# Retention stage: keys times values right behind the scores, and the state's sum ahead of the output

## The chip, the cores and the metric

The kernel runs on one core of a Trainium2 chip. The metric is device time in microseconds; three runs of the kernel before took 440.08, 441.63 and 442.58 us, median 441.63. Five engines work side by side, each through its own queue in program order, and wait for one another on semaphores: TensorE (PE), VectorE (DVE), ScalarE (ACT), GpSimd (POOL) and SyncE (SP, which here only issues transfers).

## The reference

Three layers follow one another. Only the first is touched; its output feeds a mixture of experts that picks one expert per token, and that feeds an attention of four experts of which each token mixes two.

```python
B, H, S, D = q.shape                      # 2, 8, 768, 64
gamma = 1.0 - 2.0 ** (-5.0 - np.arange(H))
for t in range(S):                        # retention
    state = gamma * state + outer(k[:, :, t], v[:, :, t])
    y[:, :, t] = D ** -0.5 * (q[:, :, t] @ state)
# experts: per token e = argmax(x @ w_gate), or the expert of the token before
# where sigmoid(x @ w_local) >= 0.5; out = p[e] * (relu(x @ w1[e]) @ w2[e])
# then: causal attention of 4 experts, each token takes its best 2
```

## The kernel before

**Blocks.** The 1536 tokens (2 sequences of 768) are cut into 12 blocks of 128 (NB = 12, C = 6 to a sequence). In each block the retention is computed as a product inside the block plus the contribution of a state carried from block to block. The last block of a sequence (5 and 11) computes no state, and the first (0 and 6) uses none.

**TensorE** does, per block i: `block_scores` (L1102, keys times queries, 16 matmuls in the trace, PSUM banks 0 and 1); `rows_and_gates` of block i-1 (L1144, the output turned into rows of tokens together with the gate's logits, banks 4 and 5); the routing's small work of earlier blocks (`turn_fresh`, L1156, and `turn_places`, L1165); `chunk_out`, which is `state_out` (L1110, queries times the state, in bank 3) and the block's own part (L1123, added in bank 3); and last `block_kv` (L1136, keys times values, bank 2), what the block adds to the state. `block_kv(i)` waits for the block's rows of keys (`keys_rows_in`) and for the state of the block before (`state_ready`), since that is made out of the same bank 2; that v_dec of its block is there it need not ask, because `chunk_out` in front of it has.

**ScalarE** does, per block i: a copy for the routing (`kept`, L550, in odd blocks from 3 on), the token rows of block i-1 (`token_rows`, L542, xrow; waits for `gates_ready`), the decayed values of block i+1 (`decay_values`, L521, eight instructions into v_dec, two buffers), and the decayed state (`decay_state`, L533, four instructions into state, two buffers), in this order.

**VectorE** does, per block i: `mask_scores` (L745, the scores masked into probs), `sum_gates` of block i-1 (L752, logits), the routing's choices and counts of earlier blocks (`fresh_choice`, `count_places`, `read_places`), `block_x` (L758, the block's output, decayed, into xT) and `block_state` (L765, what the block adds plus the state so far, into state_sum; not in blocks 0, 5, 6 and 11). In blocks 0 and 6 ScalarE makes the state straight from bank 2.

**SyncE** loads keys, queries and values two blocks ahead, in rings of three buffers (`load_turned`, `load_plain`); the loads of block i wait for `scores_done`, `y_done`, `v_ready` and `kv_done` of blocks i-3 (for the keys' rows of the state before last). **GpSimd** scatters the token rows of every two blocks to their experts' places in memory (L448) as soon as VectorE has the places (`read_places`).

Behind the stage: the last scatters land, the first tile of tokens is loaded, padding is written for the experts, the second tile is loaded, and then expert by expert the tiles run through w1 and w2 (L1224 to L1241). Nothing there is changed.

The order on each engine is the order of the loops in the code; nothing plans it anew.

Of the kernel before, what the change touches and what calls it, by code (L numbers as in the profile page):

```python
# [18 lines left out]
C = S // P  # L19
# [86 lines left out]
def build_kernel(nc, qT, kT, kR, vR, wgate, w1, w2, w2nd, wo, decay, small, out):  # L106
# [3 lines left out]
    with ExitStack() as ctx:  # L110
# [8 lines left out]
        def sem(name):  # L119
            return ctx.enter_context(nc.semaphore(name))  # L120
# [101 lines left out]
        v_ready, table_set = sem("v_ready"), sem("table_set")  # L222
# [45 lines left out]
        def r_col(c):  # L268
            return route_i[0:1, bass.ds(c, 1)]

        closing = {z - 1: g for g, (_, z) in enumerate(GROUPS)}

        def states_before(i):

            return i // C * (C - 1) + min(i % C, C - 1)
# [28 lines left out]
        def half_rows(par):  # L304
            return slice(par * HD, (par + 1) * HD)
# [435 lines left out]
        def _(dve):  # L741
            def mask_scores(i):
                dve.wait_ge(scores_done, i + 1)
                dve.wait_ge(y_done, i)
                dve.tensor_tensor(probs[:, :, :], bank[:, 0:2, :].rearrange("p a (h t) -> p (a h) t", t=P),  # L745
                                  lead[:, L_CAUSAL:L_CAUSAL + P].unsqueeze(1).to_broadcast([P, H, P]),
                                  ALU.mult).then_inc(probs_ready, 1)

            def sum_gates(j):
                dve.wait_ge(xrow_done, j + 1)  # L750
                parts = bank[:, 4:6, :].rearrange("p a (c n) -> p (a c) n", n=2 * P)[:, :, P:RW]
                dve.reduce_sum(logits[:, j, :], parts.rearrange("p c n -> p n c"), AX.X).then_inc(gates_ready, 1)  # L752

            def block_x(i):
                dve.wait_ge(y_done, i + 1)
                if i >= 2:
                    dve.wait_ge(xrow_done, i - 1)
                dve.tensor_tensor(xT[:, i % 2, :], bank[:, 3, :], ydec[:, :], ALU.mult).then_inc(xT_ready, 1)  # L758

            def block_state(i):  # L760
                n = states_before(i) + 1
                grown = bank[:, 2, 0:HP * HD].rearrange("p (a e) -> p a e", e=HD)
                dve.wait_ge(kv_done, n)
                dve.wait_ge(state_ready, n - 1)
                dve.tensor_tensor(state_sum[:, :, :], grown, state[:, i % 2, :, :], ALU.add).then_inc(state_step, 1)  # L765
# [41 lines left out]
            def count_places(g):  # L807

                a, z = GROUPS[g]
                w, s, before = (z - a) * P, g % 2, (g - 1) % 2  # L810
                end = (GROUPS[g - 1][1] - GROUPS[g - 1][0]) * P
                dve.wait_ge(keepT_ready, g + 1)
                dve.tensor_tensor_scan(sel[:, s, 0:w], keepT[:, s, 0:w], bank[0:E, 6, 0:w],
                                       sel[:, before, end - 1:end] if g else 0.0, ALU.mult, ALU.add).then_inc(sel_ready, 1)
                dve.wait_ge(sel_ready, g + 1)
                dve.tensor_tensor_scan(cnt[:, s, 0:w], ones[:, 0:w], sel[:, s, 0:w],
                                       cnt[:, before, end - 1:end] if g else 0.0, ALU.mult, ALU.add).then_inc(cnt_ready, 1)
                dve.wait_ge(cnt_ready, g + 1)
                if g >= 2:
                    dve.wait_ge(places_done, g - 1)  # L820
                dve.scalar_tensor_tensor(post[:, s, 0:w], cnt[:, s, 0:w], cst[0:E, C_EBASE:C_EBASE + 1], sel[:, s, 0:w],
                                         ALU.add, ALU.mult).then_inc(post_ready, 1)

            def read_places(g):
                a, z = GROUPS[g]
                at = bank[:, 7, 0:(z - a) * (E + 1)].rearrange("p (j n) -> p j n", n=E + 1)
                dve.wait_ge(places_done, g + 1)
                dve.tensor_scalar(posi[:, a:z], at[:, :, 0], -1.0, None, ALU.add).then_inc(pos_ready, 1)
                dve.tensor_copy(places[:, a:z, :], at).then_inc(places_read, 1)
# [4 lines left out]
            for i in range(NB):  # L834
                mask_scores(i)
                if i == 0:
                    dve.wait_ge(ydec_in, 16)
                    dve.wait_ge(small_in, 16)
                if i >= 1:
                    sum_gates(i - 1)  # L840
                if i - 1 in closing:
                    fresh_choice(closing[i - 1])
                if i - 2 in closing:
                    count_places(closing[i - 2])
                if i - 3 in closing:
                    read_places(closing[i - 3])
                block_x(i)
                if 0 < i % C < C - 1:
                    block_state(i)
            last = len(GROUPS) - 1  # L850
            count_places(last - 1)
            sum_gates(NB - 1)
# [240 lines left out]
        def _(pe):  # L1093
            def block_scores(i):
                s = i % RING
                pe.wait_ge(turned_in[s], 32 * (i // RING) + 32)
                pe.wait_ge(probs_ready, i)
                for hp in range(HP):
                    at = slice(hp * P, (hp + 1) * P)
                    for par in range(2):  # L1100
                        own = half_rows(par)
                        last = pe.matmul(bank[:, par, at], kt_in[own, s, at], q_in[own, s, at], start=True, stop=True)  # L1102
                last.then_inc(scores_done, 1)
# [24 lines left out]
            def block_kv(i):  # L1128
                n = states_before(i)
                s = n % RING  # L1130
                pe.wait_ge(keys_rows_in[s], 16 * (n // RING) + 16)
                pe.wait_ge(state_ready, n)
                for hp in range(HP):
                    for par in range(2):
                        at = slice((2 * hp + par) * HD, (2 * hp + par + 1) * HD)
                        last = pe.matmul(bank[half_rows(par), 2, hp * HD:(hp + 1) * HD], k_in[:, s, at],  # L1136
                                         v_dec[:, i % 2, at], start=True, stop=True)
                last.then_inc(kv_done, 1)

            def rows_and_gates(j):  # L1140
                pe.wait_ge(xT_ready, j + 1)
                pe.wait_ge(xrow_ready, j)
                for c in range(DC):
                    last = pe.matmul(bank[:, 4 + c // 2, (c % 2) * 2 * P:(c % 2) * 2 * P + RW],  # L1144
                                     xT[:, j % 2, c * P:(c + 1) * P], row_gate[:, c, :], start=True, stop=True)
                last.then_inc(xrow_done, 1)

            def turn_fresh(g):
                a, z = GROUPS[g]
                pe.wait_ge(fresh_ready, g + 1)  # L1150
                pe.wait_ge(keepT_ready, g)
                pe.wait_ge(sel_ready, g)
                for kind in range(2):
                    for j in range(a, z):
                        at = (GMAX * kind + j - a) * P
                        last = pe.transpose(bank[0:E, 6, at:at + P], fr[:, j, kind, :], ident)  # L1156
                last.then_inc(freshT_done, 1)

            def turn_places(g):
                a, z = GROUPS[g]  # L1160
                pe.wait_ge(post_ready, g + 1)
                pe.wait_ge(pos_ready, g)
                pe.wait_ge(places_read, g)
                for j in range(z - a):
                    last = pe.matmul(bank[:, 7, j * (E + 1):(j + 1) * (E + 1)], post[:, g % 2, j * P:(j + 1) * P],  # L1165
                                     cst[0:E, C_PICK:C_PICK + 1 + E], start=True, stop=True)
                last.then_inc(places_done, 1)
# [3 lines left out]
                pe.matmul(bank[:, 7, 0:2 * P], zero[:, 0:P], zero[:, 0:2 * P], start=True, stop=True)  # L1171
            for i in range(NB):
                block_scores(i)
                if i == 1:
                    pe.wait_ge(ident_set, 1)
                    pe.wait_ge(gate_in, 16)
                if i >= 1:
                    rows_and_gates(i - 1)
                if i - 2 in closing:
                    turn_fresh(closing[i - 2])  # L1180
                if i - 3 in closing:
                    turn_places(closing[i - 3])
                chunk_out(i)
                if i % C < C - 1:
                    block_kv(i)
            last_g = len(GROUPS) - 1
            turn_fresh(last_g - 1)
            rows_and_gates(NB - 1)
# [231 lines left out]
```

## Time and profile before

| what | value |
|---|---|
| median of three runs | 441.63 us |
| profiled execution | 441.96 us, its span 440.4 us |
| granted TensorE clock, mean | 0.969 |
| TensorE busy | 400.6 us, 91% |
| VectorE busy | 250.3 us, 57% |
| ScalarE busy | 230.3 us, 52% |
| GpSimd busy | 79.0 us, 18% |

The span is the time between the first and the last recorded instruction; the execution's time is 1.6 us longer. Busy shares are of the whole span. A timeline row merges the instructions of one line that follow one another and gives their count; a bracket behind it tells how long the engine had been idle before and what released it ("remote": no releaser found among the recorded engines). Matmuls overlap, so that a row's length is a little more than the distance to the next row's start.

### The profile page before, as it was taken

To read this page: it belongs to the slowest core of one execution; us is meant where nothing else is said; L and a number is where in the kernel's file an instruction comes from. 1 tells how busy PE (TensorE), PEld (TensorE's weight loads), DVE (VectorE), ACT (ScalarE), POOL (GpSimd) and SP (SyncE) were. 2 spreads that over 40 slices of the span, in tenths; PEclk is the share of its full clock that TensorE was granted. 3 is DMA by queue.
4 is the path that set the end of the run, shared out by engine and by line. 5 is a ranking of instruction groups with operands and counts; after the bars stand their busy time and mean duration, and the time that the engine had idled before them with its cause. 6 is when DMAs were issued, how large, how long until landed. Compare 5 with 4: busy or idle time off the path is not lost.

```text
span 440.4 us, 9525 instructions
## 1 busy us (share of the span) xinstructions
PE 400.6 (91%) x3224; PEld 357.2 (81%) x3225; DVE 250.3 (57%) x483; ACT 230.3 (52%) x502; POOL 79.0 (18%) x100
## 2 busy tenths in 40 slices
PE   6999995397999999999999996599899899989987
PEld 5888783296999999999989895499787789978875
DVE  1576778775474746464646454335877441586740
ACT  4866665154464646464646462135666452466643
POOL 1011112011010101010000000730288300025330
PEclk9999998589999999999999999599999999999999
DMA  8958795777877776767767921542200030220003
GB/s 267 347 187 278 248 392 185 243 254 244 287 260 248 262 258 237 279 240 264 250 202 267 328 102 45 150 137 74 71 1 2 2 115 29 71 71 0 0 0 143
DMA packets 32354, 77.55 MB, mean 176 GB/s; under 512 B 3834, under 2 KB 4090, under 8 KB 32330
## 3 DMA queue, kind: packets, MB, share of 16 engines
q1 hardware_dynamic: 25642, 58.28, 39.2%
q0 software_dynamic: 4224, 14.68, 9.7%
q10 hardware_dynamic: 2464, 4.27, 2.7%
q8 instruction: 14, 0.23, 0.2%
q14 instruction: 10, 0.08, 0.1%
HBM read 56.18 MB, written 17.89 MB: 168 GB/s over the span
## 4 chain that ended last, share of the span: by engine, by line
PE 74%; issue 10%; DMA 7%; POOL 2%; DVE 2%; ACT 2%; SPq 1%; POOLq 1%; ACTq 0%; DVEq 0%
PE bank L1239 7%; PE bank L1240 7%; PE bank L1241 7%; PE bank L1226 6%; PE bank L1224 6%; PE bank L1225 6%; PE bank L1343 5%; PE bank L1328 5%; PE bank L1310 3%; PE bank L1314 3%; PE bank L1285 3%; PE bank L1284 3%; PE bank L1286 3%; POOL tokens_by_expert L448 2%; DMA tokens_by_expert<-zero 2%
## 5 line engine op out<-in xcount | busy, mean ns | idle before, releaser
L1224 PE MATMUL bank<-xh,w1h 128*128 128x240 f32 x256 | 71.1, 278 | 0.9 <-DVE xl L904 0.9
L1225 PE MATMUL bank<-xl,w1h 128*128 128x240 f32 x256 | 70.9, 277 | 0.0
L1226 PE MATMUL bank<-xh,w1l 128*128 128x240 f32 x256 | 70.8, 277 | 0.0
L898 DVE TENSOR_TENSOR w2l<-raw,w2h 128x1024 fp32r<-128x1024 f32 x32 | 37.2, 1221 | 42.7 <-ACT w2h L582 42.6
L582 ACT ACTIVATE w2h<-raw 128x1024 fp32r<-128x1024 f32 x32 | 31.7, 1051 | 47.8 <-PE bank L1241 45.7
L1239 PE MATMUL bank<-w2h,hh 128*128 128x512 f32 x128 | 50.6, 395 | 0.0
L1224 PEld LDWEIGHTS bank<-xh,w1h 128*128 128x128 f32 x256 | 49.4, 193 | 1.3 <-DVE xl L904 1.0
L499 POOL TENSOR_SCALAR att<-att,stat,mixw 128x128 f32<-128x128 f32 (+5 forms) x48 | 34.1, 719 | 88.9 <-DVE stat L1054 88.9
L1240 PE MATMUL bank<-w2l,hh 128*128 128x512 f32 x128 | 49.9, 390 | 0.0
L1241 PE MATMUL bank<-w2h,hl 128*128 128x512 f32 x128 | 49.8, 389 | 0.0
L1225 PEld LDWEIGHTS bank<-xl,w1h 128*128 128x128 f32 x256 | 49.4, 193 | 0.3
L1226 PEld LDWEIGHTS bank<-xh,w1l 128*128 128x128 f32 x256 | 49.4, 193 | 0.0
L898 DVE TENSOR_TENSOR w1l<-raw,w1h 128x1024 fp32r<-128x1024 f32 x32 | 37.0, 1219 | 0.6
L1046 DVE TENSOR_REDUCE stat<-bank 128x1 f32<-128x128 f32 (+5 forms) x48 | 29.5, 622 | 12.2 <-PE bank L1314 11.8
L686 ACT ACTIVATE att<-bank,stat 128x128 f32<-128x128 f32 (+5 forms) x48 | 30.4, 634 | 11.1 <-DVE stat L1046 10.8
L947 DVE SCALAR_TENSOR_TENSOR hl<-bank,hh 128x480 fp32r<-128x480 f32 x32 | 20.1, 655 | 27.5 <-ACT hh L623 27.5
L623 ACT ACTIVATE hh<-bank 128x480 fp32r<-128x480 f32 x32 | 17.4, 571 | 28.3 <-PE bank L1226 23.7
L1328 PE MATMUL bank<-cst,att 128*128 128x128 f32 x168 | 26.9, 277 | 4.9 <-ACT attT L698 3.3
L582 ACT ACTIVATE w1h<-raw 128x1024 fp32r<-128x1024 f32 x32 | 31.3, 1065 | 0.0
L456 POOL DMA_DIRECT2D xr<-tokens_by_expert x8 | 5.8, 728 | 127.9 <-PE bank L1203 115.0
L1241 PEld LDWEIGHTS bank<-w2h,hl 128*128 128x128 f32 x128 | 24.0, 188 | 5.1
L1239 PEld LDWEIGHTS bank<-w2h,hh 128*128 128x128 f32 x128 | 24.0, 188 | 4.8
(161 smaller groups left out, 863.3 us busy)
## 6 DMA issues: line engine op xcount, KB each, us to landing
raw<-in_w SPq DMA_DIRECT2D x64, 512.0 KB, 6.2
tokens_by_expert<-zero POOLq DMA_DIRECT2D x8, 512.0 KB, 6.5
xr<-tokens_by_expert POOLq DMA_DIRECT2D x8, 512.0 KB, 4.2
kt_in<-in_kT SPq DMA_DIRECT2D x12, 256.0 KB, 4.9
q_in<-in_qT SPq DMA_DIRECT2D x12, 256.0 KB, 3.5
out<-osb SPq DMA_DIRECT2D x12, 256.0 KB, 2.0
outputs_by_expert<-zero SPq DMA_DIRECT2D x6, 480.0 KB
v_in<-in_vR SPq DMA_DIRECT2D x11, 256.0 KB, 4.2
```

The lines of the kernel that those rows point to most:

```text
L499: pool.tensor_scalar(att_rows(n), att_rows(n), stat[:, qb, 6 + par:7 + par], mixw[:, qb, e:e + 1], ALU.mult, ALU.mult).then_inc(att_ready, 1)
L582: act.activation(dst, raw[:, q, :], ACT.Copy).then_inc(w_hi, 1)
L686: act.activation(att_rows(n), scores_psum(n, (qb + 1) * P), ACT.Exp, bias=stat[:, qb, par:par + 1], accum_out=stat[:, qb, 2 + par:3 + par] ...
L898: dve.tensor_tensor(part(low), raw[:, q, :], part(high).bitcast(F32), ALU.subtract).then_inc(w_lo, 1)
L1046: dve.reduce_max(stat[:, qb, par:par + 1], psum, AX.X, negate=True).then_inc(rowmax_ready, 1)
L1224: pe.matmul(to, w1h[:, dc, at], xh[:, dc, 0:TILE], start=(dc == 0), stop=False)
L1225: pe.matmul(to, w1h[:, dc, at], xl[:, dc, 0:TILE], start=False, stop=False)
L1226: last = pe.matmul(to, w1l[:, dc, at], xh[:, dc, 0:TILE], start=False, stop=(dc == DC - 1))
L1239: pe.matmul(to, hh[:, fb, at], w2h[:, fb, :], start=(fb == 0), stop=False)
L1240: pe.matmul(to, hh[:, fb, at], w2l[:, fb, :], start=False, stop=False)
L1241: last = pe.matmul(to, hl[:, fb, at], w2h[:, fb, :], start=False, stop=(fb == FB - 1))
L1328: last = pe.transpose(bank[:, to, i * P:(i + 1) * P], att_rows(n)[:, kb * P:(kb + 1) * P], ident)
```

## The change

TensorE does `block_kv(i)` directly behind `block_scores(i)`, ahead of `rows_and_gates(i-1)`, where it was the last item of the block. As the values are now used ahead of `chunk_out`, `block_kv` gets a wait for them (`v_ready`). On VectorE `block_state(i)` and `block_x(i)` change places.

```diff
--- before.py
+++ after.py
@@ -844,9 +844,9 @@
                     count_places(closing[i - 2])
                 if i - 3 in closing:
                     read_places(closing[i - 3])
-                block_x(i)
                 if 0 < i % C < C - 1:
                     block_state(i)
+                block_x(i)
             last = len(GROUPS) - 1
             count_places(last - 1)
             sum_gates(NB - 1)
@@ -1129,6 +1129,7 @@
                 n = states_before(i)
                 s = n % RING
                 pe.wait_ge(keys_rows_in[s], 16 * (n // RING) + 16)
+                pe.wait_ge(v_ready, i + 1)
                 pe.wait_ge(state_ready, n)
                 for hp in range(HP):
                     for par in range(2):
@@ -1171,6 +1172,8 @@
                 pe.matmul(bank[:, 7, 0:2 * P], zero[:, 0:P], zero[:, 0:2 * P], start=True, stop=True)
             for i in range(NB):
                 block_scores(i)
+                if i % C < C - 1:
+                    block_kv(i)
                 if i == 1:
                     pe.wait_ge(ident_set, 1)
                     pe.wait_ge(gate_in, 16)
@@ -1181,8 +1184,6 @@
                 if i - 3 in closing:
                     turn_places(closing[i - 3])
                 chunk_out(i)
-                if i % C < C - 1:
-                    block_kv(i)
             last_g = len(GROUPS) - 1
             turn_fresh(last_g - 1)
             rows_and_gates(NB - 1)
```

## Rows read from the trace of the kernel before

**Rows 1.** Windows, retention stage: us, then busy (count) of each engine, granted clock, DMA.
```profile
6.40:75.70 69.30, 61.20 (x851) 53.20 (x850) 47.16 (x130) 44.20 (x156) 10.67 (x12) 0.99 0.79 279
```

**Rows 2.** Chain that ended last, 60 to 104 us: start, length, what.
```profile
76.92 2.99 DMA tokens_by_expert<-xrow,posi
...
102.36 1.10 PE bank L1203 x8
```

**Rows 3.** Timeline of TensorE: start, length, line, operation, count [idle before <-releaser].
```profile
13.43 1.09 PE L1110 MATMUL bank<-q_in,state 64*64 64x128 f32 x16 [0.46 <-ACT state L533]
...
15.37 0.63 PE L1136 MATMUL bank<-v_dec,k_in 128*64 128x64 f32 x16
15.93 1.16 PE L1102 MATMUL bank<-q_in,kt_in 64*128 64x128 f32 x16
17.02 1.21 PE L1144 MATMUL bank<-row_gate,xT 128*128 128x137 f32 x8
18.16 1.09 PE L1110 MATMUL bank<-q_in,state 64*64 64x128 f32 x16
...
21.76 1.21 PE L1144 MATMUL bank<-row_gate,xT 128*128 128x137 f32 x8
...
23.34 1.09 PE L1110 MATMUL bank<-q_in,state 64*64 64x128 f32 x16
...
26.94 1.21 PE L1144 MATMUL bank<-row_gate,xT 128*128 128x137 f32 x8
...
55.15 1.09 PE L1110 MATMUL bank<-q_in,state 64*64 64x128 f32 x16 [0.82 <-ACT state L533]
...
58.75 1.21 PE L1144 MATMUL bank<-row_gate,xT 128*128 128x137 f32 x8
...
62.93 1.16 PE L1102 MATMUL bank<-q_in,kt_in 64*128 64x128 f32 x16
...
66.42 1.09 PE L1110 MATMUL bank<-q_in,state 64*64 64x128 f32 x16 [0.75 <-ACT state L533]
```

**Rows 4.** Timeline of ScalarE, same columns.
```profile
12.38 0.90 ACT L533 ACTIVATE state<-bank,lead 128x64 f32<-128x64 f32 x4
...
14.71 2.02 ACT L521 ACTIVATE v_dec<-v_in,lead 128x64 f32<-128x64 f32 x8 [0.88 <-DMA v_in<-in_vR]
16.64 1.06 ACT L533 ACTIVATE state<-state_sum,lead 128x64 f32<-128x64 f32 x4
...
19.00 2.01 ACT L521 ACTIVATE v_dec<-v_in,lead 128x64 f32<-128x64 f32 x8
...
24.20 2.00 ACT L521 ACTIVATE v_dec<-v_in,lead 128x64 f32<-128x64 f32 x8
...
53.94 1.06 ACT L533 ACTIVATE state<-state_sum,lead 128x64 f32<-128x64 f32 x4 [2.49 <-DVE state_sum L765]
```

**Rows 5.** Tile k_in: time from issue to landing of its loads.
```profile
DMA to landing us min/median/max: 3.2/4.6/7.9
```

**Rows 6.** Timeline of VectorE, retention stage.
```profile
33.61 1.23 DVE L745 TENSOR_TENSOR probs<-bank,lead 128x1024 f32<-128x1024 f32 x1 [1.12 <-PE bank L1102]
...
43.50 1.23 DVE L745 TENSOR_TENSOR probs<-bank,lead 128x1024 f32<-128x1024 f32 x1 [2.41 <-remote]
...
64.75 0.42 DVE L765 TENSOR_TENSOR state_sum<-bank,state 128x256 f32<-128x256 f32 x1 [1.48 <-remote]
65.09 1.22 DVE L745 TENSOR_TENSOR probs<-bank,lead 128x1024 f32<-128x1024 f32 x1
...
69.38 0.67 DVE L758 TENSOR_TENSOR xT<-bank,ydec 128x512 f32<-128x512 f32 x1
```

**Rows 7.** Timeline of GpSimd, second scatter of the fourth pair.
```profile
63.20 0.96 POOL L448 DMA_INDIRECT tokens_by_expert<-xrow,posi  x1 [0.30 <-issue]
```

**Rows 8.** Timeline of SyncE, a load of keys that waits for scores.
```profile
43.49 0.33 SPq L363 DMA_DIRECT2D kt_in<-in_kT  x1
```

**Rows 9.** Windows, one microsecond at the stage's end, columns as in rows 1.
```profile
73.00:74.00 1.00, 0.42 (x3) 0.29 (x2) 0.54 (x3) 0.86 (x2) 0.96 (x1) 0.83 0.00 0
```

## The prediction

> **What bounds the kernel now.** I read the windows first, to see which stretch holds the edited code, then the chain of waits, to see whether that stretch sets the end, then the timelines of TensorE, ScalarE and VectorE side by side, because the change only reorders instructions. In the retention stage (6.4 to 75.7 us) TensorE works 61.2 of 69.3 us at full clock and no other engine above 48 [rows 1]; what to see is that it is nearly full and still has 8 us of holes. The chain shows what the stage's end means: it runs through the last scatter of tokens (from 76.92 us) and a line of transfers to the first transposes of a tile at 102.36 us, after which the expert matmuls follow without a break [rows 2]. Everything in that line waits for the scatter or for what follows it. So I take a later end of the stage as later by as much at the end of the kernel.
>
> Number the blocks 0 to 11. From L1144 to L1144 one costs TensorE 21.76 - 17.02 = 4.74 us, or 26.94 - 21.76 = 5.18 where routing work stands behind it [rows 3]. In block 2 the scores (L1102) start at 15.93, the rows and gates of block 1 (L1144) at 17.02, the state's part of the output (L1110) at 18.16, behind it the block's own part (L1123) and, last, keys times values (L1136) [rows 3]. Beside it ScalarE does, per block and in this order, the token rows (xrow, L542), the values of the next block (v_dec, L521) and the state (L533): in block 1 v_dec at 14.71 and the state at 16.64, in block 2 v_dec at 19.00 [rows 4]. Today the state is wanted only by L1110, the third item of TensorE's block, and mostly comes in time; it does not at 13.43, 55.15 and 66.42, idle 0.46, 0.82 and 0.75 us [rows 3].
>
> **The change part by part.** No instruction is added but one wait; no operand changes. (1) The 16 matmuls of L1136 take 15.93 - 15.37 = 0.56 us [rows 3]; they leave the end of a block and stand behind its scores. As work that is nothing. (2) The new wait on the values (v_ready) is for v_dec of the same block. (3) VectorE's state_sum goes before the output, so ScalarE can start the state as soon as it is through with v_dec; it gains nothing beyond that, as ScalarE's own order keeps v_dec ahead.
>
> What costs is the wait that L1136 already has, for the state of the block before (its PSUM bank is read by VectorE for it). Behind it in TensorE's queue now stand L1144, L1110 and L1123, and on L1144 hang the gates, the token rows, v_dec, and, behind v_dec, the next state. That closes a ring: L1136(i), L1144, logits, xrow, v_dec(i+1), state(i), L1136(i+1). Its length, from rows of before: L1136 0.56; from the start of L1144 to the start of v_dec 19.00 - 17.02 = 1.98; from the start of v_dec to the start of the state behind it 16.64 - 14.71 = 1.93; from the start of the state to TensorE's next instruction 55.15 - 53.94 = 1.21 [rows 3, 4]. Sum 5.68 us. Where transposes of the fresh choices stand behind L1144 (odd blocks from 3 on) ScalarE copies them first, and L1144 to v_dec is 24.20 - 21.76 = 2.44, sum 6.14. The ring is longer than the 4.7 to 5.2 us of TensorE's own work, so TensorE waits ahead of L1136 in every block with a state.
>
> Laid out from 13.43 us, where the first state reaches TensorE [rows 3] and cannot come earlier (it is behind v_dec of block 1 on ScalarE, 12.38 [rows 4]): L1136 of block 1 at 13.43, of 2 at 19.11, of 3 at 24.79, of 4 (ring with the copy) at 30.93. Block 5 has no state: from L1144 to the next scores took 62.93 - 58.75 = 4.18 in block 10, L1136 in it, and block 4 has the same contents; now L1136 stands first instead of last, so scores 5 start at 35.11, L1144 at 36.20. Then 23.34 - 21.76 = 1.58 to L1110 and 15.37 - 13.43 = 1.94 for L1110 and L1123 together: scores 6 at 39.72, done 40.81. The values of block 6 are ready at 36.20 + 2.44 + 2.17 = 40.81 too (2.17: 2.02 for the eight instructions and 0.15 until TensorE goes on, as from 12.38 + 0.90 to 13.43), so the new wait on v_ready costs nothing there; elsewhere the state, which is behind those values on ScalarE, is the later of the two. L1136 of block 6 at 40.81; its state is taken straight from PSUM, 13.43 - 12.38 = 1.05: block 7 at 40.81 + 0.56 + 1.98 + 1.93 + 1.05 = 46.33, block 8 at 52.47, 9 at 58.15, 10 at 64.29, and scores 11 at 64.29 + 4.18 = 68.47 against 62.93: **5.5 us later**. The keys' loads don't disturb this: they were issued two blocks ahead and the slowest landed in 7.9 us [rows 5]; at the start, where L1136 comes some 2 us earlier than before (13.43 against 15.37 in block 1), I allow nothing for them.
>
> Two terms remain, both from the same oddity. VectorE started the products of block 5 at 33.61, 6.67 us after the start of L1144 in block 4 (26.94), and those of block 7 at 43.50 with "remote" as releaser [rows 6]: what TensorE reports while GpSimd generates the second scatter of a pair is seen only some 0.6 us behind it (the fourth pair's second scatter ends at 63.20 + 0.96 = 64.16 [rows 7], the report of L1136 is seen at 64.75 [rows 6]). SyncE's load that waits for the same scores went at 43.49 [rows 8], so it is the report that is late, not VectorE. The Trainium skill would lead one elsewhere: "SBUF — State Buffer", section "Who interferes with whom", lets VectorE and GpSimd block each other only in a two-port mode or with two SBUF inputs, and these products have one of theirs in PSUM; by it this delay would be zero and the sum would end at the low bound below.
> - Last block: the pair moves with L1144 of block 10 (64.85 against 58.75, +6.10), so scores 11 are seen at 64.75 + 6.10 = 70.85 against 65.09: **+5.8**. Seen at once, 1.2 us after their start, it would be 69.7: +4.6. From there VectorE runs without a hole to the last output (69.38 [rows 6]), which starts the tail; I take +5.8, for in each of the four pairs one report was late in this way.
> - Block 5: its products would start at 31.49 + (33.61 - 26.94) = 38.16; with 1.23 for them, an estimate of 0.7 for logits and xrow behind them and 2.17 for v_dec, L1136 of block 6 comes at 42.2, 1.4 us late. The scores may also be reported before the second scatter, then 0. I take the middle, 0.7.
>
> Sum +6.5 us, bounds +4.6 and +7.2. Holes that go (0.82 and 0.75 ahead of L1110) are in it, since the new timetable has none there. Profiled execution 441.96 (span 440.4 and 1.6 outside); 441.96 + 6.5 = 448.5. The median shown is 0.3 below the profiled execution: **448.1 us**.
>
> **Rivals.**
> (a) Faster, TensorE fed earlier. If the state were ready by the end of the scores, L1136 would fill at no cost, VectorE's earlier sum would bring the state forward, and the three waits of 0.46, 0.82 and 0.75 ahead of L1110 [rows 3] would go: 441.6 - 2.0 = 439.6. It decides at the ring: 5.68 us would have to be below 4.74. For it: ScalarE did wait for state_sum in the late blocks (state only at 53.94 although v_dec had been done). Against it: in block 2, without such a wait, the state of block 1 ran from 16.64 to 17.70, while the scores were over at 17.02: already there L1136 would have stood. Chance 0.05.
> (b) The later end is taken up again behind the stage, or the ring is closed in fewer blocks: 441.6, no change. Against it: from 76.92 to 102.36 each transfer waits for the one before [rows 2]. Chance 0.04.
> (c) TensorE's clock falls as well. Between the scores of block 1 (done at about 11.2) and 13.43 there will be a hole of some 2.2 us, where 0.46 us was. At 73 to 74 us the granted clock left 1.00 after a stretch with little work (0.42 us busy, 0.83 granted) [rows 9]. At 1.2 instead of 2.4 GHz one block's 4.7 us of TensorE work take 9.4 against a ring of 5.7, so up to 3.7 more, about half of it likely: 448.1 + 2 to 3 = 450.6. "TensorE: Matmul & The Clock Gate" of the Trainium skill, section "What's actually happening", has the clock gated down again when the engine has been idle; before, the trace kept 1.00 over this place. Chance 0.07.
>
> **How the numbers follow.** My case has 0.84: own range 446.3 to 449.0 from the bounds, less 0.3 and with 0.2 to 0.3 of scatter. Toward the other cases I widen to 445.0 and 450.3, where about 0.15 is left out. About 0.5% (2.2 us) is what a measurement of this kernel can tell from no change. Faster 0.05, same 0.04, slower 0.91.
>
> **What would show it.** The steps are right if L1136 has an idle time ahead of it put down to ACT state L533, of 0.4 to 1.2 us in blocks 2, 3, 4 and 7 to 10 and some 2 us in block 1; if ScalarE no longer waits for state_sum; if L1144 follows L1136 directly; and if the last scatter starts about 6 us later with the same distance from there to the transposes that stood at 102.36. Wrong: L1136 right behind L1102 without a hole (rival a); a shift of the stage that is gone at the first tile (b); matmuls of twice the length from 13 us on (c); a waiting L1136 put down to the keys' DMA, which I priced at nothing.

## The result and the profile after

The changed kernel took 448.78 us (median of four runs, 447.48 to 450.05), the kernel before 441.0 us beside it (440.08 to 442.58): a ratio of 1.0172, with a 95% interval from 1.0127 to 1.0218, or 7.6 us (5.6 to 9.6) more. Forecast were 448.1 us and a range of 445.0 to 450.3.

The profiled execution took 449.3 us, its span is 447.8. The changed file has one line more ahead of them, so TensorE's old L1136 and L1144 are L1137 and L1145 here, and the two lines of VectorE's keep their numbers. First the window over the stage, columns as in [rows 1], and two rows of the chain of waits that answer to [rows 2]:

```profile
6.40:82.00 75.60, 63.04 (x852) 53.15 (x850) 47.97 (x132) 43.55 (x156) 10.78 (x12) 0.99 0.72 256
```

```profile
83.08 2.76 DMA tokens_by_expert<-xrow,posi
...
108.82 1.97 PE bank L1204 x8
```

The stage's last scatter goes out at 83.08 instead of 76.92 us, 6.16 later, and the tile's transposes behind it start at 108.82 instead of 102.36, 6.46 later. TensorE carries out the same instructions (852 recorded, 851 before) in a stretch that is 6.3 us longer. Its busy time is 1.8 us more (63.04 against 61.20), as lines that follow one another start a little further apart: 0.61 us from L1137 to the next line where it was 0.56, and 1.03 from L1123 to the next instead of 0.92. The row for the moved line in the list of waits, who waited for whom, total, times and longest:

```profile
PE bank L1137 <- ACT state L533: 7.9, 8, 2.6
```

In the kernel before no wait stood ahead of this line. Here there are eight, 7.9 us in all, and they name the state. Each stands ahead of the moved matmuls; TensorE's timeline, as in [rows 3]:

```profile
14.21 0.69 PE L1137 MATMUL bank<-v_dec,k_in 128*64 128x64 f32 x16 [2.63 <-ACT state L533]
14.82 1.21 PE L1145 MATMUL bank<-row_gate,xT 128*128 128x137 f32 x8
...
19.90 0.69 PE L1137 MATMUL bank<-v_dec,k_in 128*64 128x64 f32 x16 [0.73 <-ACT state L533]
20.51 1.21 PE L1145 MATMUL bank<-row_gate,xT 128*128 128x137 f32 x8
...
25.59 0.69 PE L1137 MATMUL bank<-v_dec,k_in 128*64 128x64 f32 x16 [0.73 <-ACT state L533]
...
31.76 0.69 PE L1137 MATMUL bank<-v_dec,k_in 128*64 128x64 f32 x16 [0.78 <-ACT state L533]
...
47.43 0.69 PE L1137 MATMUL bank<-v_dec,k_in 128*64 128x64 f32 x16 [1.06 <-ACT state L533]
...
53.73 0.69 PE L1137 MATMUL bank<-v_dec,k_in 128*64 128x64 f32 x16 [0.90 <-ACT state L533]
...
59.41 0.69 PE L1137 MATMUL bank<-v_dec,k_in 128*64 128x64 f32 x16 [0.19 <-ACT state L533]
...
65.71 0.69 PE L1137 MATMUL bank<-v_dec,k_in 128*64 128x64 f32 x16 [0.90 <-ACT state L533]
...
70.04 1.16 PE L1102 MATMUL bank<-q_in,kt_in 64*128 64x128 f32 x16
```

Read the starts of L1137: 14.21, 19.90, 25.59, 31.76. The distances are 5.69, 5.69 and 6.17 us, where a block took 4.74 or 5.18 [rows 3]. Later 47.43, 53.73, 59.41 and 65.71: 6.30, 5.68, 6.30. The pace of the stage is set by the ring, not by TensorE's own work. The ring's other half is in ScalarE's timeline, as in [rows 4]:

```profile
11.25 2.02 ACT L521 ACTIVATE v_dec<-v_in,lead 128x64 f32<-128x64 f32 x8 [0.38 <-DMA v_in<-in_vR]
13.17 0.89 ACT L533 ACTIVATE state<-bank,lead 128x64 f32<-128x64 f32 x4
...
16.79 2.00 ACT L521 ACTIVATE v_dec<-v_in,lead 128x64 f32<-128x64 f32 x8
18.70 1.05 ACT L533 ACTIVATE state<-state_sum,lead 128x64 f32<-128x64 f32 x4
...
22.48 2.01 ACT L521 ACTIVATE v_dec<-v_in,lead 128x64 f32<-128x64 f32 x8
24.39 1.05 ACT L533 ACTIVATE state<-state_sum,lead 128x64 f32<-128x64 f32 x4
...
50.49 2.00 ACT L521 ACTIVATE v_dec<-v_in,lead 128x64 f32<-128x64 f32 x8
52.52 1.06 ACT L533 ACTIVATE state<-state_sum,lead 128x64 f32<-128x64 f32 x4
```

From 16.79 v_dec, at 18.70 the state right behind it, at 19.90 TensorE goes on (1.20 later); 22.48, 24.39, 25.59 is the same once more. ScalarE no longer waits for the sum in front of the state in these blocks: v_dec is what the state stands behind. In block 7 it is another thing (v_dec at 50.49, the state at 52.52, which is 2.03 instead of 1.91 later). VectorE's timeline shows which:

```profile
50.13 0.73 DVE L813 TENSOR_TENSOR_SCAN sel<-keepT,sel,bank 8x256 f32<-8x256 f32 x1 [0.65 <-ACT keepT L550]
...
51.68 0.47 DVE L821 SCALAR_TENSOR_TENSOR post<-cnt,cst,sel 8x256 f32<-8x256 f32 x1
52.08 0.41 DVE L765 TENSOR_TENSOR state_sum<-bank,state 128x256 f32<-128x256 f32 x1
...
71.25 1.23 DVE L745 TENSOR_TENSOR probs<-bank,lead 128x1024 f32<-128x1024 f32 x1 [0.40 <-PE bank L1102]
...
75.55 0.67 DVE L758 TENSOR_TENSOR xT<-bank,ydec 128x512 f32<-128x512 f32 x1
```

The scan that starts at 50.13 waits for ScalarE's copy (keepT), and the sum stands behind the counts, at 52.08: the state begins 0.44 later. So in the odd blocks with a state from 3 on (3, 7 and 9) a second ring, through keepT, the counts and the sum, is as long as the first or 0.1 us longer. The masked scores of the last block start at 71.25, 1.21 after the scores (70.04): their report was not late.

### The profile page after: what moved, and what is told of

Its sections match the earlier page's. It is cut to its first block, busy times and chain, and to the rows that moved or that the text cites. A ratio compares the mean times of both kernels' runs of the same rounds, so it can differ in the third digit from the quotient of the medians.

```text
span 447.8 us, 9525 instructions
## 1 busy us (share of the span) xinstructions
PE 404.0 (90%) x3224; PEld 358.8 (80%) x3225; DVE 251.5 (56%) x483; ACT 230.0 (51%) x502; POOL 78.9 (18%) x100
## 4 chain that ended last, share of the span: by engine, by line
PE 72%; issue 11%; DMA 7%; ACT 4%; POOL 2%; DVE 2%; SPq 1%; POOLq 1%; ACTq 0%; DVEq 0%
PE bank L1240 7%; PE bank L1241 7%; PE bank L1242 7%; PE bank L1225 6%; PE bank L1226 6%; PE bank L1227 6%; PE bank L1344 5%; PE bank L1329 4%; PE bank L1311 3%; PE bank L1315 3%; PE bank L1286 3%; PE bank L1285 2%; PE bank L1287 2%; POOL tokens_by_expert L448 2%; DMA tokens_by_expert<-zero 2%
```

## The experiments

All twelve kernels were profiled, the two of the comparison twice. The ratios, with their intervals, are against runs of the kernel before in the same group: 441.0 us beside the changed kernel, 439.6 to 440.0 us in the three later groups. Since the total has more in it than the stage, I read off each trace how long the stage takes from the start of block 1's v_dec, which hangs on the first loads, to the last scatter:

| kernel | v_dec of block 1 | last scatter | between | ratio to before |
|---|---|---|---|---|
| before, first profile | 10.46 | 76.92 | 66.46 | |
| before, once more | 10.48 | 74.83 | 64.35 | |
| changed, first profile | 11.25 | 83.08 | 71.83 | 1.0172 (1.0127 to 1.0218) |
| changed, once more | 10.22 | 82.06 | 71.84 | |
| pe_only | 10.37 | 86.01 | 75.64 | 1.0287 (1.0217 to 1.0356) |
| dve_only | 10.29 | 74.59 | 64.30 | 1.0046 (1.0007 to 1.0085) |
| kv_mid | 11.46 | 76.30 | 64.84 | 1.0035 (0.9999 to 1.0070) |
| two_banks | 10.72 | 76.26 | 65.54 | 1.0039 (1.0002 to 1.0076) |
| state_first | 10.86 | 77.78 | 66.92 | 1.0074 (1.0038 to 1.0110) |
| block1_late | 10.54 | 81.01 | 70.47 | 1.0151 (1.0095 to 1.0207) |
| sum_early | 10.76 | 82.30 | 71.54 | |
| changed, short v_dec | 10.50 | 79.19 | 68.69 | |
| before, short v_dec | 10.76 | 74.65 | 63.89 | |
| both edits | 11.02 | 77.02 | 66.00 | |

**kv_mid: the moved matmuls behind L1145 instead of ahead of it.**

```diff
                 block_scores(i)
-                if i % C < C - 1:
-                    block_kv(i)
...
                     turn_places(closing[i - 3])
+                if i % C < C - 1:
+                    block_kv(i)
                 chunk_out(i)
```

> The changed kernel, with L1136 moved from directly behind the scores to directly ahead of the output (behind L1144 and the routing's small work); the wait on the values and VectorE's new order stay. Ring theory (TensorE waits ahead of L1136 for the state, and L1144 behind it feeds the values and the next state): L1144 is no longer behind the wait, so the ring is open; no idle time ahead of L1136 over 0.3 us, the stage's last scatter at 75 to 76 us (76.92 before, 83.08 changed), 439.5 to 441 us, 7 to 9 below the changed kernel. Rival (the early sum on VectorE, or keys times values ahead of the output as such, is what costs): stays above 445.

The stage takes 64.84 us, 7.0 less than changed, and TensorE's timeline has no wait ahead of this line after block 1:

```profile
14.43 0.69 PE L1137 MATMUL bank<-v_dec,k_in 128*64 128x64 f32 x16 [1.63 <-ACT state L533]
...
18.18 1.21 PE L1145 MATMUL bank<-row_gate,xT 128*128 128x137 f32 x8
19.32 0.69 PE L1137 MATMUL bank<-v_dec,k_in 128*64 128x64 f32 x16
19.93 1.09 PE L1110 MATMUL bank<-q_in,state 64*64 64x128 f32 x16
```

18.18, 19.32, 19.93: nothing idle between. The rival falls. What I missed is the sign at the end: I expected it somewhat below the kernel before (439.5 to 441 where that stood at 441.6), and beside its own runs of before it is at 1.0035, which can't be told from no change. The waits ahead of L1110 that it was to save are not in the second profile of the kernel before (below).

**two_banks: place and order as changed, but the wait for the state of the block before goes.**

```diff
-                pe.wait_ge(state_ready, n)
+                if n > 1:
+                    pe.wait_ge(state_ready, n if i == C else n - 1)
+                if i == C + 1 or i == C + 3:
+                    pe.wait_ge(places_read, i // 2 - 1)
...
-                        last = pe.matmul(bank[half_rows(par), 2, hp * HD:(hp + 1) * HD], k_in[:, s, at],
+                        last = pe.matmul(bank[half_rows(par), 7 if i % 2 else 2, hp * HD:(hp + 1) * HD], k_in[:, s, at],
...
+                pe.wait_ge(state_step, (3, 4, 5, 7, 8, 8, 8)[g])     # turn_places
```

and block_state reads bank 7 in odd blocks.

> The changed kernel with L1136's place and VectorE's order kept, but its results in two PSUM banks by turns (bank 7 in odd blocks), so that it waits for the state of two blocks ago and no longer for that of the block before. Waits that keep bank 7's other users apart are added (for the places read, and for the sum taken). Ring theory: only the values are left in the ring, 0.56 + 1.98 + 2.17 = 4.71 us, or 5.17, under TensorE's own 4.8 and 5.3: no waits of the state's ahead of L1136 after block 1, where the values come at about 12.7 us and cost some 0.5 to 1 us against before. Last scatter at 75.3 to 76.3 us (74.83 and 76.92 before, 83.08 changed), 0 to 2 us above before, 6 or so below the changed kernel. Rival (the place behind the scores costs for another reason than this wait): 446 or more.

All that is idle on TensorE in front of the moved line (L1140 in this file) in twelve blocks, and the next wait behind:

```profile
12.88 0.69 PE L1140 MATMUL bank<-v_dec,k_in 128*64 128x64 f32 x16 [1.21 <-ACT v_dec L521]
...
42.81 0.69 PE L1140 MATMUL bank<-v_dec,k_in 128*64 128x64 f32 x16 [0.21 <-issue]
...
69.46 1.21 PE L1148 MATMUL bank<-row_gate,xT 128*128 128x137 f32 x8 [1.14 <-DVE xT L758]
```

The state is gone from the releasers. 65.54 us for the stage, 6.3 less than changed, and 1.0039 against 1.0172 in time. This is the direct proof: the place behind the scores costs little; the wait for the state in that place costs the rest. What the place itself costs is 1.2 us of the stage (65.54 against 64.35): the two waits, and a block that takes TensorE 4.89 us (L1140 at 12.88 and 17.77) where it took 4.74.

The wait asks for more than the bank needs. What L1137 overwrites in blocks 2 to 4 and 8 to 10 is read by VectorE's sum alone. In the changed kernel that sum was done at 16.59 us for block 1, before the scores of block 2 were (19.17); TensorE went on at 19.90, since the code has it wait for ScalarE's state, made behind v_dec. Only in blocks 1 and 7 does the state itself read the bank. A wait for the sum (`state_step`) in place of the state would keep one bank; no run here tried it, so what it gives is not shown.

**pe_only and dve_only: each half alone.** dve_only is the kernel before with the two lines of VectorE exchanged; pe_only is the changed kernel with them as before:

```diff
+                block_x(i)
                 if 0 < i % C < C - 1:
                     block_state(i)
-                block_x(i)
```

> TensorE's part of the change alone; VectorE keeps output before sum. Ring theory: the sum now stands behind xT, which waits for L1123, so the ring runs through L1136, L1144, L1110, L1123, xT, state_sum and the state: 0.56 + 1.14 + 1.02 + 1.02 + 0.12 + 0.61 + 0.45 + 1.21 = 6.13 us, 6.66 with transposes, instead of 5.69 and 6.2 to 6.3: some 3 us more than the changed kernel, 451 to 452.5. Rival (VectorE's new order costs a good part of the 7.8 us): below the changed kernel, 442 to 446.

> VectorE's part of the change alone; TensorE as before. Ring theory: no ring. xT now waits for L1136 and the sum: 0.56 + 0.12 + 0.45 + 0.61 + 0.12 = 1.86 us behind L1123, while L1136 and the scores give 1.65 of cover, so 0.2 us a block ahead of L1144, 1.6 in all, against the waits for the state (0.82 and 0.75) that become shorter: 440 to 443 us. Rival (VectorE's order is what costs): 446 or more.

```profile
13.33 0.69 PE L1137 MATMUL bank<-v_dec,k_in 128*64 128x64 f32 x16 [2.16 <-ACT state L533]
...
19.51 0.69 PE L1137 MATMUL bank<-v_dec,k_in 128*64 128x64 f32 x16 [1.22 <-ACT state L533]
...
25.69 0.69 PE L1137 MATMUL bank<-v_dec,k_in 128*64 128x64 f32 x16 [1.22 <-ACT state L533]
...
32.46 0.69 PE L1137 MATMUL bank<-v_dec,k_in 128*64 128x64 f32 x16 [1.37 <-ACT state L533]
```

In pe_only L1137 follows itself after 6.18, 6.18 and 6.77 us; 6.13 and 6.66 had been worked out. Its ratio of 1.0287 makes 12.6 us (9.5 to 15.7), 5 more than the whole change, where I had expected 3; the stage alone is 3.8 longer. VectorE's new order is therefore no part of the cost; it takes off 3.8 us of what TensorE's part brings. Alone it changes the stage by nothing (64.30), and its ratio, 1.0046, is at the edge of what can be told from no change.

**state_first: ScalarE's state ahead of the values.**

```diff
             for i in range(1, NB):
+                if i % C < C - 1:
+                    decay_state(i)
...
                     decay_values(i + 1)
-                if i % C < C - 1:
-                    decay_state(i)
...
                 mask_scores(i)
+                if 0 < i % C < C - 1:
+                    block_state(i)
```

> The changed kernel with VectorE's sum directly behind the masked scores and ScalarE's state ahead of the routing's copy, the token rows and the next values. Ring theory: the ring then runs through the values alone: L1136 of block i+1 waits for v_dec(i+1), which is behind the state on ScalarE. With a wait s ahead of L1136 the next one can follow 5.47 - s after it, and TensorE's own work gives 4.83 + s: s = 0.3 and 5.15 us a block against 5.69 changed and 4.74 before, so about 2 to 3 us above before: 442.5 to 444.5. Rival (only the state's wait matters, the values are no term): as before, 440 to 441. Rival (the cost is in the place of L1136 itself): 447 or more.

1.0074, so 3.3 us above before, and a stage 2.6 us above that of before's second profile (64.35). The size is as worked out, 2 to 3 us, the parts are not. A wait of 0.3 us ahead of every L1137 was forecast; the trace has 1.77 in block 1 (state), 0.30 in block 3 and 0.21 in block 7, and none that it lists in the others. Both short ones end 0.09 us after v_dec does (21.87 + 2.01, then 23.97; 42.02 + 2.01, then 44.13). So with the state first the ring through the values is about as long as TensorE's own block, and no longer a brake in every block.

**The length of v_dec.** Four instructions of 128 columns in place of eight of 64, in both kernels. The odd heads' own decay is left out; the tokens then choose other experts, more tiles are run (288 matmuls of a line instead of 256), and the totals (467.6 and 463.5 us) stand beside each other only.

```diff
-                for h in range(H):
-                    at = slice(h * HD, (h + 1) * HD)
+                for h in range(0, H, 2):
+                    at = slice(h * HD, (h + 2) * HD)
```

> The changed kernel with v_dec made by four instructions of 128 columns instead of eight of 64, each with the decay of its even head: the odd heads' own decay is left out. Ring theory: v_dec is a term of the ring. An instruction of 64 columns takes 0.24 us from start to start; one of 128 columns I put at about 0.3, so 1.2 us instead of 1.93, and each of the seven rings gets 0.7 us shorter, 5.0 instead of 5.7 us: TensorE's own 4.8 to 5.2 nearly cover it. Stage 5 to 6 us shorter, 442 to 444 us. Rival (the cost is the wait as such, or TensorE's order): at most 1 us gained, 447 or more.

> The same edit in the kernel before, as a control (the odd heads' own decay is left out). Ring theory: v_dec is on no ring there; the first state comes 0.7 us sooner, the waits of 0.8 us ahead of L1110 hang on VectorE's sum and stay: 0 to 1.5 us gained, 439 to 441. Together with the run on the changed kernel: the change then costs 2 to 4 us instead of 7.6. Rival (v_dec is simply work on the path in both): 5 us gained here as well.

The same edit takes 3.1 us off the changed kernel's stage (71.83 to 68.69) and 0.5 off the one of before (64.35 to 63.89); the two totals differ by 4.1 us instead of 7.6. So v_dec is a term of the ring, but I had expected 5 to 6 us. The first wait (1.35 instead of 2.63) and the odd blocks tell why:

```profile
12.72 0.69 PE L1137 MATMUL bank<-v_dec,k_in 128*64 128x64 f32 x16 [1.35 <-ACT state L533]
...
28.87 0.69 PE L1137 MATMUL bank<-v_dec,k_in 128*64 128x64 f32 x16 [0.77 <-ACT state L533]
...
50.10 0.69 PE L1137 MATMUL bank<-v_dec,k_in 128*64 128x64 f32 x16 [0.90 <-ACT state L533]
...
61.82 0.69 PE L1137 MATMUL bank<-v_dec,k_in 128*64 128x64 f32 x16 [0.90 <-ACT state L533]
```

The waits of blocks 4, 8 and 10 are as long as with the long v_dec (0.78, 0.90, 0.90). Something else holds the state there; the next runs test whether it is the second ring.

**The sum ahead of the routing's counts on VectorE**, with the long and with the short v_dec:

```diff
                     sum_gates(i - 1)
+                if 0 < i % C < C - 1:
+                    block_state(i)
                 if i - 1 in closing:
```

> The changed kernel with VectorE's sum directly behind the logits, ahead of the routing's choices and counts. In odd blocks there are two rings of nearly one length: through v_dec on ScalarE (6.14) and through keepT, the counts and the sum on VectorE (6.30 seen from block 7 to 8 and 9 to 10). Taking the second away alone gains 0.15 us in each of three blocks: last scatter 0.3 to 0.5 us earlier than 83.08, with the chance of the first load beside it. Rival (VectorE's queue is the main brake in odd blocks): 2 us or more.

> Both edits: v_dec by four instructions (the odd heads' own decay left out) and the sum directly behind the logits. With the short v_dec alone the last scatter came at 79.19, 3.9 us earlier instead of the 5 to 6 I had expected, and the waits of 0.8 to 0.9 us stayed in blocks 4, 8 and 10. If the ring through VectorE holds those, this edit frees them: 0.56 + 2.44 + 1.17 + 1.21 = 5.38 against TensorE's 5.3, so 0.8 us in each of three blocks, last scatter at 76.5 to 77. If something else holds them: 79 as before.

Alone it takes 0.3 us off the stage, and the ring of the odd blocks is 6.15 us instead of 6.30. With the short v_dec it takes 2.7 more, and two waits are all that is left ahead of L1137:

```profile
13.25 0.69 PE L1137 MATMUL bank<-v_dec,k_in 128*64 128x64 f32 x16 [0.87 <-ACT state L533]
...
43.50 0.69 PE L1137 MATMUL bank<-v_dec,k_in 128*64 128x64 f32 x16 [0.33 <-ACT state L533]
```

Two rings of one length: taking away either gains little in odd blocks, taking away both 5.8 us (71.83 to 66.00).

**block1_late: block 1 as before.**

```diff
-                if i % C < C - 1:
+                if i % C < C - 1 and i != 1:
                     block_kv(i)
...
                 chunk_out(i)
+                if i == 1:
+                    block_kv(i)
```

> The changed kernel, but in block 1 L1136 stays behind the output as before. There the wait for the first state (2.63 us in the changed kernel's trace) kept L1144 of block 0 from running in its shade. Ring theory: L1144 (1.14) goes back into the wait; L1136 (0.61) is then on the path behind L1123, so the ring starts 1.1 to 1.3 us sooner and the rest is unchanged: 1.1 to 1.3 us below the changed kernel, 447.3. Rival (the first wait costs nothing, the loads set the start): no difference.

The stage is 1.36 us shorter. In time the two ratios, 1.0151 and 1.0172, can't be told apart; this one rests on the traces.

**Both kernels once more.**

> The kernel before once more, for what differs between two executions of one kernel. My term of late reports (VectorE seeing scores or keys times values 1.2 to 1.8 us late while GpSimd writes the second scatter of a pair) did not come in the changed kernel, nor in two of its variants. If it belongs to the instruction order of before, waits of some 0.8 us ahead of L1110 in blocks 9 and 11 come again; if it is chance of an execution, they are gone or elsewhere, and the last scatter is up to 2 us earlier than 76.92.

> The changed kernel once more, for the scatter between executions. The waits ahead of L1136 should be the same within 0.1 us (0.7 to 1.1, and 0.2 in block 9), as they come from fixed durations; the first one moves with the landing of the second block's values (11.25 here, 10.46 and 10.48 before). The stage's last scatter 82 to 83.2 us; what lies behind it may differ by 1 to 2 us with the granted clock at the second tile.

The changed kernel's waits repeat to 0.01 us, all but the first (2.63 and 1.04), and its stage to 0.01 us (71.83 and 71.84). The kernel before does not repeat: the holes of its first profile (0.46, 0.82, 0.75 [rows 3], and 0.44 and 0.35) are all gone, and the stage is 2.1 us shorter. The sum of block 10 was late in the first profile [rows 6], and so was that of block 8, the fourth late report:

```profile
53.48 0.42 DVE L765 TENSOR_TENSOR state_sum<-bank,state 128x256 f32<-128x256 f32 x1 [1.54 <-remote]
```

VectorE's rows in the second profile, first the products of block 5, then blocks 8 and 10; below them GpSimd's second scatter of the first pair:

```profile
33.09 1.22 DVE L745 TENSOR_TENSOR probs<-bank,lead 128x1024 f32<-128x1024 f32 x1 [0.53 <-PE bank L1102]
...
51.60 0.41 DVE L765 TENSOR_TENSOR state_sum<-bank,state 128x256 f32<-128x256 f32 x1
52.55 1.23 DVE L745 TENSOR_TENSOR probs<-bank,lead 128x1024 f32<-128x1024 f32 x1 [0.53 <-PE bank L1102]
...
62.05 0.41 DVE L765 TENSOR_TENSOR state_sum<-bank,state 128x256 f32<-128x256 f32 x1
63.00 1.23 DVE L745 TENSOR_TENSOR probs<-bank,lead 128x1024 f32<-128x1024 f32 x1 [0.53 <-PE bank L1102]
```

```profile
32.86 0.98 POOL L448 DMA_INDIRECT tokens_by_expert<-xrow,posi  x1 [0.30 <-issue]
```

The sum starts at 51.60 and 62.05 with no releaser named "remote". In the stage that name stands in front of VectorE's work in the first profile of before only, and in none of the other thirteen. The products of block 5 start at 33.09, 1.21 us after their scores (31.88), in the middle of the second scatter (32.86 to 33.84): here a report made beside a second scatter was seen at once.

## Why the prediction was right

**The ring** was right in its terms. 5.68 us had been put together from rows of before; 5.69 was measured, twice in a row and in both profiles. Its parts were taken out or moved one by one: the wait for the state (two_banks), the place of L1145 behind it (kv_mid), v_dec and the state on ScalarE (short v_dec, state_first), the sum on VectorE (pe_only). One wait fell outside the forecast of 0.4 to 1.2 us: 0.19 ahead of block 9.

**Odd blocks** were mis-sized: 6.14 us forecast, 6.17 measured in block 3 and 6.30 in blocks 7 and 9. The step said that ScalarE's copy makes L1144 to v_dec longer, and stopped there. It left out that the same copy starts VectorE's counts, and that the sum stands behind these. That is 0.16 us in each of two blocks; with the sum ahead of the counts (sum_early) the ring was 6.15.

**The moment from which the ring runs**, 13.43, was taken as fixed. It hangs on loads, of the values or of what ScalarE copies ahead of them: v_dec of block 1 began between 10.22 and 11.46 us in fourteen profiles, 11.25 in the one of after, and L1137 follows 2.96 behind it in both profiles of the changed kernel. The first L1137 stood at 14.21, 0.8 us later than laid out.

**TensorE's own work** was priced as unchanged. The block behind 4 and 10 has no wait for the state, and from L1137 to the next scores they took 4.33 us (31.76 to 36.09, 65.71 to 70.04) instead of 4.18, 0.3 us in the two. With the odd blocks' 0.3 and the later start that makes most of the 1.6 us by which the last scores came later than laid out (70.04 instead of 68.47).

**The late reports** were the step that failed. I added 1.2 us for the last block and 0.7 for block 5, because the trace of before showed four such delays, and read them as a property of the kernel. Neither came: the last products started 1.21 us after their scores, and L1137 of block 6 stood right behind the scores (40.80, 41.89). The second profile of before has none either. For the same reason the holes of 0.82 and 0.75 us ahead of L1110 were no property of before: its stage takes 64.35 us there, not 66.46.

**How the errors met.** The forecast puts the last scatter at 76.92 + 6.5 = 83.4 us; it came at 83.08. In it 1.9 us of late reports that did not come stand against 1.6 us that the timetable up to the last scores was short. The time was met better than its parts, and that is luck. The forecast rise was also taken from a stage that had itself 2.1 us of waits too many: without the late reports' terms it was 4.6 us, and the stage of the changed kernel takes 7.5 us more than that of the second profile of before (71.83 - 64.35).

**Nothing was taken up behind the stage**, as forecast (rival b): from the last scatter to the end of the span it is 363.5 us in both profiles of before, and 364.7 and 365.9 in those of after. The excess, forecast at nothing, lies at the second tile and is told below. This distance is not fixed: over all kernels but the three with the short v_dec it runs from 361.7 (block1_late) to 367.3 (two_banks), partly because the second tile comes 22.9 to 26.3 us after the last scatter. So single profiles carry the argument for the stage, and the ratios that for the time.

**The clock** did not fall in the stage (rival c): granted 0.99 over it, and 1.00 from 12 to 14 us, in the hole of 2.6 us. The rule of the Trainium skill that I had weighed ("TensorE: Matmul & The Clock Gate", section "What's actually happening") says that idleness brings the gate down; here 2.6 us of it did not, while at the second tile waits of 2 to 3.7 us did in seven profiles (below).

**Rival a** would have needed a ring under 4.74 us; it took 5.69.

## What to carry to other kernels

When an instruction moves forward in a queue, list the waits it brings along, and follow what stands behind it until it comes back: if the chain returns to the same wait, its length is the new time of a block, whatever the engine's load is. Price such a ring over every engine it can pass through, for the second longest is what is left when the first is shortened. And take a hole in one profile as a property of the kernel only when a second profile shows it.

## What the runs showed of the hardware

A profile of one execution had waits of VectorE and of SyncE on TensorE's reports that ended 1.3 to 1.6 us late [rows 6 to 8], each 0.5 to 0.6 us after the end of a second scatter of GpSimd; thirteen other profiles, with the same scatters, had none. What makes them was not found. The Trainium skill's "SBUF — State Buffer", section "Who interferes with whom", says that a VectorE instruction with at most one input in SBUF does not contend with GpSimd; the thirteen profiles agree, and for the one it leaves the cause open.

The granted clock behind the stage differs from execution to execution. TensorE waits 0.3 to 3.7 us for the second tile, and afterwards the clock is sometimes at its lower level. For the changed kernel, windows of 2 us, columns as in [rows 1]:

```profile
107.00:109.00 2.00, 0.18 (x1) 0.18 (x2) 0.62 (x1) 0.00 (x0) 0.00 (x0) 0.81 0.87 322
109.00:111.00 2.00, 2.00 (x9) 1.92 (x9) 0.40 (x1) 0.77 (x2) 0.00 (x0) 0.50 0.83 338
111.00:113.00 2.00, 2.00 (x9) 1.62 (x8) 1.58 (x3) 2.00 (x3) 0.45 (x1) 0.84 0.08 31
```

0.81, 0.50 and 0.84 granted from 107 to 113 us, and the eight transposes took 1.97 instead of 1.10 us. In both profiles of before it stayed at 1.00 around the second tile, with waits of 2.56 and 1.12 us; in the second one of after it stood until 109 and fell then to 0.59 and 0.55; in two_banks, with a wait of 2.90, it was down from 101 to 109 us. Seven of the fourteen profiles have this fall. The length of the wait alone does not decide it: it came after 1.96 us (both edits) and stayed away after 3.34 (changed, short v_dec). Its cost can be read from the transposes of the second tile to those of the third: 22.7 to 22.8 us in the seven profiles without it, 24.0 to 24.4 in six with it and 25.5 in two_banks, so 1.3 to 2.7 us. That covers what the tail of the changed kernel's first profile has more than before's (364.7 against 363.5). Whether the change makes this fall likelier, by the later tile, these runs can't tell.
